# Turning the operands of the down product round in the first of two mixture-of-experts layers

## The edit

For experts 0 to 6 the down product takes 128-column blocks of the weights as stationary operand and the 416 columns of hidden values as moving one. It comes out by channel, in four quarters of 128 channels in banks 2 and 3. VectorE copies each quarter to one of two buffers, and TensorE transposes it back, in four pieces, into the four banks from which the rows are copied; the turning back of a quarter stands one quarter later, that of the last one in the next unit's up product. So the copies of the rows move into the next unit's splitting of hidden values. Expert 7 keeps the form of before. SP requests a unit's rows before it stores the results of the unit two earlier; TensorE loads a loop's bound inside an up product; GpSimd loads its wait values earlier.

```diff
         x_tile = shared[:, 3084:3084 + DM]
         h_tile = shared[:, 3600:3600 + F]
         unit_rows = [shared[:, j * DM:(j + 1) * DM] for j in range(UB)]
+        turned_y = [shared[:, 3072 + j * U:3072 + (j + 1) * U] for j in range(2)]
         late_rows = [shared[:, 3072 + j * DM:3072 + (j + 1) * DM] for j in range(AHEAD - UB)] + unit_rows
         y_rows = [shared[:, (UB + j) * DM:(UB + j + 1) * DM] for j in range(2)]
         ones = shared[:, 5136:5136 + P // 2].bitcast(BF16)
...
                 dve.tensor_tensor(arena[:, lo:lo + PIECE], ring[:, slot * PIECE:(slot + 1) * PIECE],
                                   arena[:, hi:hi + PIECE].bitcast(F32), ALU.subtract).then_inc(w_low, 1)
+            def copy_down(u, d):
+                dve.wait_ge(down_done, DB * u + d + 1)
+                if d > 1:
+                    dve.wait_ge(down_turned, (DB - 1) * u + d - 1)
+                dve.tensor_copy(turned_y[d % 2], bank(2 + d % 2, U)).then_inc(down_copied, 1)
+
+            def next_rows(u):
+                split_rows(u + 1, 0)
+                split_rows(u + 1, 1)
+                copy_down(u, 0)
+                split_rows(u + 1, 2)
+                copy_down(u, 1)
+                split_rows(u + 1, 3)
+                copy_down(u, 2)
+                copy_down(u, 3)
+
+            first = dve.value_load(meta[0:1, FIRST + E - 1:FIRST + E], min_val=E - 1, max_val=UNITS - 1)
             dve.sem_inc(z.y_copied, 2 * UB)
+            dve.sem_inc(down_copied, DB)
             for b in range(UB):
                 split_rows(0, b)
             for f in range(FB):
                 hidden(0, f)
                 if f < PIECES // 2:
                     first_lower(PIECES // 2 + f)
-            with dve.Fori(0, units - 1) as u:
+            next_rows(0)
+            with dve.Fori(1, first) as u:
+                for f in range(FB):
+                    hidden(u, f)
+                    if f < UB:
+                        copy_rows(u, f)
+                next_rows(u)
+            copy_rows(first, 0)
+            copy_rows(first, 1)
+            with dve.Fori(first, units) as u:
+                for f in range(FB):
+                    hidden(u, f)
+                    if 0 < f < UB // 2 + 1:
+                        copy_rows(u, f + 1)
                 for b in range(UB):
                     split_rows(u + 1, b)
-                    copy_rows(u + 1, b)
-                for f in range(FB):
-                    hidden(u + 1, f)
-            for b in range(UB):
-                split_rows(units, b)
-                copy_rows(units, b)
+                    if b < UB // 2:
+                        copy_rows(u + 1, b)
+            copy_rows(units, 2)
+            copy_rows(units, 3)
         def tile_work(dve, z):
...
             sp.wait_ge(z.scattered, 16 * NT * 2)
             load_unit(2)
             with sp.Fori(3, units) as u:
+                load_unit(u)
                 store_unit(u - 2)
-                load_unit(u)
             store_unit(units - 2)
             sp.wait_ge(z.tile_turned, UB * units)
             sp.sem_inc(z.x_landed, 16 * UB)
...
                     for t in range(NT):
                         gather_results(gp, 0, t, x_tiles[:, t, :]).then_inc(gathered[t], 16)
                     low_parts(1, 0, 0, PIECES // 2, PIECES)
+                    stored = [gp.value_load(reach[0:1, j:j + 1], min_val=0, max_val=UB // 2 * UNITS) for j in range(2 * GROUPS)]
+                    units = gp.value_load(meta[0:1, COUNT:COUNT + 1], min_val=LEAST_UNITS, max_val=UNITS)
                     for g in range(GROUPS):
                         group = range(g * NT // 3, (g + 1) * NT // 3)
-                        evens, odds_of = (gp.value_load(reach[0:1, 2 * g + c:2 * g + c + 1], min_val=0,
-                                                        max_val=UB // 2 * UNITS) for c in range(2))
-                        gp.wait_ge(st[0].y_stored[0], 16 * evens + 32)
+                        gp.wait_ge(st[0].y_stored[0], 16 * stored[2 * g] + 32)
                         gp.sem_inc(passed, 1)
-                        gp.wait_ge(st[0].y_stored[1], 16 * odds_of + 32)
+                        gp.wait_ge(st[0].y_stored[1], 16 * stored[2 * g + 1] + 32)
                         gp.sem_inc(passed, 1)
                         if g == 1:
-                            units = gp.value_load(meta[0:1, COUNT:COUNT + 1], min_val=LEAST_UNITS, max_val=UNITS)
                             gp.wait_ge(st[0].tile_turned, UB * units + UB)
                             gp.sem_inc(passed, 1)
                         for t in group:
...
             for s in range(2):
                 z = st[s]
                 pe.sem_inc(z.h_done, 1)
-                pe.sem_inc(z.y_done, 1 if s else UB)
+                if s:
+                    pe.sem_inc(z.y_done, 1)
                 pe.sem_inc(z.h_split, 2 if s else 4)
                 pe.wait_ge(small_landed, 48)
                 if s == 0:
...
                     mm.then_inc(z.logits, 1)
                 if s == 1:
-                    pe.wait_ge(st[0].x_split, 2 * UB * end + 2 * UB)
+                    pe.wait_ge(st[0].x_split, 2 * UB * bounds[E] + 2 * UB)
                 for t in range(NT if s == 1 else 0):
                     pe.wait_ge(combined, t + 1)
                     need(pe, z.x_low, t - 1)
...
                         for f in range(FB):
                             pe.wait_ge(z.h_split, 2 * FB * u + 2 * f + 2)
                             o = bank(2 + f % 2, U)
+                            if f == 1 and e < E - 1:
+                                turn_down(u, DB - 1, 0)
                             for k in range(DB):
                                 at_f = first + k * F + f * P
                                 hi, lo = arena[:, at_f:at_f + P], arena[:, at_f + DB * F:at_f + DB * F + P]
...
                                 pe.matmul(o, hi, x_lo, start=False, stop=False)
                                 mm = pe.matmul(o, lo, x_hi, start=False, stop=(k == DB - 1))
                             mm.then_inc(z.h_done, 1)
+                            if f == 3 and e < E - 1:
+                                bounds.append(bound(e + 2))
                     def unit_down(u, b, e):
                         second = half_place(0, e, 1)
...
                             mm = pe.matmul(o, h_lo, hi, start=False, stop=(f == FB - 1))
                         mm.then_inc(z.y_done, 1)
+                    def turned_down(u, d, e):
+                        second = half_place(0, e, 1)
+                        if d == 0:
+                            pe.wait_ge(w_low, PIECES * e + PIECES)
+                            pe.wait_ge(z.h_split, 2 * FB * u + 2 * FB + 2)
+                        o = bank(2 + d % 2, U)
+                        for f in range(FB):
+                            if d < 2 and f == FB - 1:
+                                pe.wait_ge(z.h_split, 2 * FB * u + 2 * FB + 4)
+                            at_f = second + f * DM + d * P
+                            hi, lo = arena[:, at_f:at_f + P], arena[:, at_f + DB * F:at_f + DB * F + P]
+                            pe.matmul(o, hi, unit_h(f, 0), start=(f == 0), stop=False)
+                            pe.matmul(o, hi, unit_h(f, 1), start=False, stop=False)
+                            mm = pe.matmul(o, lo, unit_h(f, 0), start=False, stop=(f == FB - 1))
+                        mm.then_inc(down_done, 1)
+
+                    def turn_down(u, d, after=1):
+                        pe.wait_ge(down_copied, DB * u + d + 1 + (after - 1) * DB + DB)
+                        if d == 0:
+                            pe.wait_ge(z.y_copied, UB * u + 2 * UB)
+                        for b in range(UB):
+                            mm = pe.transpose(bank(4 + b, DM)[0:R, d * P:(d + 1) * P], turned_y[d % 2][:, b * R:(b + 1) * R],
+                                              ident[:, :])
+                            if d == DB - 1:
+                                mm.then_inc(z.y_done, 1)
+                            elif b == UB - 1:
+                                mm.then_inc(down_turned, 1)
+
+                    def bound(e):
+                        return pe.value_load(meta[0:1, FIRST + e:FIRST + e + 1], min_val=0, max_val=UNITS)
+
+                    bounds = [0, bound(1)]
                     for b in range(UB):
                         turn_rows(0, b)
                         idle_turns(4 if b < UB - 1 else 9)
                     for e in range(E):
-                        first, end = (pe.value_load(meta[0:1, FIRST + e + n:FIRST + e + n + 1], min_val=0, max_val=UNITS)
-                                      for n in range(2))
-                        with pe.Fori(first, end) as u:
+                        with pe.Fori(bounds[e], bounds[e + 1]) as u:
                             unit_up(u, e)
-                            for b in range(UB):
-                                turn_rows(u + 1, b)
-                                unit_down(u, b, e)
```

(21 more changed lines are left out.)

## The program it belongs to

```python
def _moe_ref(x, w_gate, w_noise, noise, w1, w2):      # x 1536 x 512, w1 8 x 512 x 1024, w2 8 x 1024 x 512
    ...
    top2 = np.argpartition(-noisy_logits, 2, axis=1)[:, :2]
    ...
    for e in range(E):
        for k in range(2):
            mask = top2[:, k] == e
            ...
            h = np.maximum(x[mask] @ w1[e], 0.0)
            out[mask] += top2_w[mask, k, None] * (h @ w2[e])
    return out.astype(np.float32)

def reference(**kwargs):
    ...
    attn_out = _attn_ref(**attn_kwargs)
    ...
    x = _moe_ref(x=x, **moe_kwargs)
    return _moe2_ref(x=x, **moe2_kwargs)
```

## Baseline

| | |
|---|---|
| median of three runs | 896.14 us (895.25 to 898.0) |
| profiled execution, its own time | 897.08 us |
| span of its trace | 895.3 us |
| TensorE matmuls busy | 829.9 us, 93% |
| TensorE weight loads busy | 704.9 us, 79% |
| VectorE / ScalarE / GpSimd busy | 510.1 / 368.2 / 556.5 us |
| chain that ended last | PE 85%, DVE 5%, issue 3%, ACT 2%, DMA 2%, POOL 1% |

### Profiler output for the unedited kernel

How to read it: one execution, slowest core, us unless ns; L and a number is a source line. 1 busy time by engine, 2 the same in 40 slices (tenths; PEclk the granted TensorE clock), 3 DMA queues, 4 the chain that set the end, 5 groups by cost and what they waited for, 6 DMA issues and landing times.

```text
span 895.3 us, 15518 instructions
## 1 busy us (share of the span) xinstructions
PE 829.9 (93%) x4660; PEld 704.9 (79%) x4661; DVE 510.1 (57%) x959; ACT 368.2 (41%) x622; POOL 556.5 (62%) x373
## 2 busy tenths in 40 slices
PE   4899999999998399999999999999975999999994
PEld 3688888888887397979788888879744788888883
DVE  5888888888885773524343434334366454444451
ACT  2877877877875321322121111112433044442110
POOL 7667567476550688946363544446854699996484
PEclk9999999999999599999999999999986999999998
DMA  7854753853796577745354443435784677776332
GB/s 156 256 155 118 241 158 98 248 169 87 272 418 232 166 254 244 257 140 179 127 171 136 157 150 125 152 113 154 226 288 139 150 230 235 230 251 188 118 105 105
DMA packets 79030, 165.61 MB, mean 185 GB/s; under 512 B 27980, under 2 KB 28748, under 8 KB 77966
## 3 DMA queue, kind: packets, MB, share of 16 engines
q1 hardware_dynamic: 45822, 76.97, 27.9%
q10 hardware_dynamic: 26192, 65.54, 22.8%
q0 software_dynamic: 6976, 22.57, 7.9%
HBM read 107.00 MB, written 58.05 MB: 184 GB/s over the span
## 4 chain that ended last, share of the span: by engine, by line
PE 85%; DVE 5%; issue 3%; ACT 2%; DMA 2%; POOL 1%; SPq 0%; POOLq 0%; ACTq 0%; DVEq 0%
PE banks L1651 6%; PE banks L1649 6%; PE banks L1650 6%; PE banks L1688 6%; PE banks L1690 6%; PE banks L1689 6%; PE banks L1445 6%; PE banks L1632 5%; PE banks L1633 5%; PE banks L1634 5%; PE banks L1467 4%; PE banks L1468 4%; PE banks L1436 3%; PE banks L1437 3%; PE banks L1413 3%
## 5 line engine op out<-in xcount | busy, mean ns | idle before, releaser
L898 POOL TENSOR_TENSOR arena<-raw_ring,arena 128x1024 fp32r<-128x1024 f32 x124 | 293.7, 2404 | 188.7 <-ACT arena L1109 188.1
L1109 ACT ACTIVATE arena<-raw_ring 128x1024 fp32r<-128x1024 f32 x128 | 133.7, 1058 | 376.4 <-POOL arena L898 154.7
L1279 DVE TENSOR_TENSOR arena<-banks,arena 128x384 fp32r<-128x384 f32 x192 | 99.2, 544 | 20.2 <-ACT arena L1038 20.2
L1273 DVE TENSOR_REDUCE top<-banks 128x1 f32<-128x768 f32 x96 | 91.2, 950 | 21.0 <-PE banks L1437 20.3
L1649 PE MATMUL banks<-arena 128*104 128x512 f32 x256 | 102.6, 401 | 0.0
L1038 ACT ACTIVATE arena<-banks 128x384 fp32r<-128x384 f32 x192 | 85.0, 489 | 40.9 <-PE banks L1445 39.4
L1650 PE MATMUL banks<-arena 128*104 128x512 f32 x256 | 100.4, 392 | 0.0
L1688 PE MATMUL banks<-arena,split 128*128 x240 | 96.5, 402 | 3.1 <-DVE split L629 2.0
L563 DVE COPY tokens_and_shared<-banks 104x512 f32<-104x512 f32 x32 | 22.1, 692 | 126.9 <-PE banks L1651 126.9
L1690 PE MATMUL banks<-arena,split 128*128 x240 | 93.9, 391 | 0.0
L1689 PE MATMUL banks<-arena,split 128*128 x240 | 93.7, 390 | 0.0
(11 more groups left out here) (222 smaller groups left out, 1577.7 us busy)
## 6 DMA issues: line engine op xcount, KB each, us to landing
raw_ring<-in_moe_w ACTq DMA_DIRECT2D x125, 512.0 KB, 4.0
rows_by_slot<-arena SPq DMA_DIRECT2D x14, 960.0 KB
results_by_slot<-arena SPq DMA_DIRECT2D x11, 832.0 KB
raw_ring<-in_q SPq DMA_DIRECT2D x40, 192.0 KB, 3.6
raw_ring<-in_k SPq DMA_DIRECT2D x40, 192.0 KB, 4.0
results_by_slot<-tokens_and_shared SPq DMA_DIRECT2D x32, 208.0 KB
rows_by_slot<-arena SPq DMA_DIRECT2D x5, 1028.0 KB
tokens_and_shared<-rows_by_slot SPq DMA_DIRECT2D x24, 208.0 KB
```

Of the source, the lines that this page charges most:

```text
L898: gp.tensor_tensor(arena[:, lo:lo + PIECE], ring[:, slot * PIECE:(slot + 1) * PIECE], arena[:, hi:hi + PIECE].bitcast(F32), ALU.subtract). ...
L1109: act.activation(arena[:, hi:hi + PIECE], ring[:, slot * PIECE:(slot + 1) * PIECE], ACT.Copy).then_inc(w_high, 1)
```

## Forecast, written ahead of the run

The prediction took TensorE to bound the kernel: 896.1 us, less about 17 for seven units at net 2.4 each, plus about 1 for the exposed last copy, gave 880 us, range 873 to 889.

## Timing with the edit

The edit saved 0.98% of the run time.

| | before | after |
|---|---|---|
| median | 896.11 us (895.25 to 898.0, four runs) | 888.2 us (887.12 to 888.66, four runs) |
| span of the trace | 895.3 us | 886.2 us |
| TensorE matmuls busy | 829.9 us, 93% | 815.9 us, 92% |
| VectorE busy | 510.1 us | 526.7 us |

The ratio is 0.9902, 95% interval 0.9884 to 0.992: by the medians the change takes off 7.9 us where 16 were forecast; the interval of the ratio stands for 7.2 to 10.4 us.

What follows compares the result with a forecast made beforehand.

Steps and rivals of the forecast that it cites:

- The down product gets cheaper by 4.2 us a unit and the transposes cost 1.8, net 2.4: Down product, experts 0 to 6: 96 matmuls narrowed to 416 columns save 4.2 us, sixteen transposes cost about 1.8 us.
- After expert 6 the last copy is exposed, about 1 us: End of expert 6's down product: VectorE's last quarter copy isn't covered by a next quarter's matmuls, costing about 1 us.
- Loads ahead of stores keep the rows early: SP queue: requesting a unit's rows before storing results keeps the rows early; no gain was counted for it.
- Neither the order of the queue nor the bounds adds a gain: SP queue order and TensorE's loop bounds: the bounds already cost nothing visible, and neither term adds a gain.
- The strongest way to a slower time was that the two row buffers bind and VectorE holds TensorE at a row copy: Third and fourth row copies wait for stores: 4.5 us lost against 2.4 gained per unit, about 911 us; slower 0.06.

## Looking back

### Why the prediction was right in its direction and half short in its size

The main cause of the outcome: the narrower down product saves about 2.2 us in each of seven units, 15 us in all, and one late request for the rows of unit 2 gives 5 to 7 us of that back. With nothing but that request moved ahead of two of the four stores in front of it the kernel took 881.9 us instead of 888.2, that is 14 us less than before the change. The forecast was 880 us, from 873 to 889; the measured 888.2 us lies 0.8 us inside. Since the sum had no term for the late request, that the range held is partly luck.

1. *The down product gets cheaper by 4.2 us a unit and the transposes cost 1.8, net 2.4.* The mechanism is right, the size nearly. A quarter took 5.90 us before (turned rows at 430.86 and 436.76 us) and takes 4.91 us after, four times 0.99 = 4.0 us; turning a quarter back costs 0.42 us, 1.7 us for four. That is 2.3 by parts, and from one unit to the next 41.67 us became 39.50, 2.17 less. Seven times that is 15.2 us, where 17 were forecast.
2. *After expert 6 the last copy is exposed, about 1 us.* It is, at 0.65 us: the third and the fourth quarter are turned back one right after the other there, TensorE idles 0.34 us for VectorE's copy between them, and the two take 1.37 us (599.70 to 601.07) instead of twice 0.36.
3. *Loads ahead of stores keep the rows early.* This is the step that failed. In the loop it holds, where TensorE waits for no rows of units 3 to 7; but the first loads that are concerned, those of unit 2, stand ahead of the loop, behind the four stores of unit 0. The change itself moves the copies that those stores wait for into the next up product, so the request went out at 369.05 instead of 363.54 us, while TensorE wanted the rows 2.4 us earlier than before (375.0, not 377.4). It waited 4.03 us, then ran at half its clock until 384.49 us for 2.2 more. Of the 6.7 us that unit 1 took over its neighbour, 6.1 came back in the trace when the request was moved (40.13 us instead of 46.23). The DMA engines were full then too (1.02 busy from 370 to 374 us, against 1.01 from 374 to 380 without the move), so that they alone don't explain the loss.
4. *Neither the order of the queue nor the bounds adds a gain.* For the bounds no difference is measured: with both loaded at the loop's head again the kernel took 887.4 us, and the trace shows a gap of 1.2 us at one of the heads. The order adds no gain of its own, but the gain depends on it: with the stores put first again in the loop the kernel took 898.3 us, not faster than before (896.1), since TensorE then waits for the rows of all units from 3 to 7 too, 9.9 us in all, and after the two longest waits it runs at half its clock for a while; these units took 14 us longer.
5. *The strongest way to a slower time was that the two row buffers bind and VectorE holds TensorE at a row copy.* In the kernel as changed VectorE waits 0.55 us for a store in unit 1 and TensorE does not feel it. The mechanism is real, though: with the rows of unit 2 requested ahead of all four stores, VectorE was held 6.86 us at the third row copy and TensorE 5.45 us behind it, where 2.25 us had been reckoned for such a hold, and the kernel took 888.7 us.

The sum as it came out: 15.2 us from seven units, less 6.7 us in unit 1, less 0.65 us after expert 6, is 7.8 us. The medians are 7.9 us apart and the two traces 9.1, so the agreement to a tenth is chance. Of the rest of the traces' difference, 0.4 us lies ahead of the first unit's up product (it starts at 317.23 us before, 316.81 after) and 0.9 us between the last down product and the second layer's first up product (45.3 us before, 44.5 after); none of the runs isolates either.

### What to carry to other kernels

When a change moves a consumer later (here the copies of the rows), follow everything that is queued behind it, also in the code ahead of a loop and behind it: a load that shares a queue with the stores inherits their delay. Price a late load by the wait and by what the engine's clock loses after it; here a wait of 4.03 us made its unit 6.73 us longer. And where loads and stores compete for one queue, either order can be wrong: at the first unit's stores the loads had to go between them, since behind all of them TensorE waited for rows, and ahead of all of them VectorE waited for buffers.

### What was not expected of the hardware

- TensorE's clock was halved behind one pause of a few microseconds. In the changed kernel the matmuls after a pause of 4.03 us started every 0.35 us instead of 0.188, at a granted clock of 0.50; with the bounds loaded at the loop heads the same wait was 2.79 us long, and the clock from 378 to 382 us was 0.57 all the same. With a pause of 0.41 us, and with the pauses of 0.9 to 1.5 us in the kernel with stores first in the loop, it stayed at 1.00. The Trainium skill (TensorE: Matmul & The Clock Gate, "Part 1: The HAM clock gate") says that half rate is the idle array's default and that activity lifts it; these traces agree (0.50 behind the pause, 1.00 again from 386 us on).
- Four loads of 208 KB each on one queue took 7.35 to 11.7 us from the first request until TensorE, waiting for them, used them, beside the weights' loads; the 5 us expected for the kernel with stores first in the loop were too short by a third at the least.
